# FFN and slot stage of an attention + FFN + soft-MoE kernel: eight chunks of 288 tokens become six of 384

**Profiler page.** How to read it: one execution, slowest core, us unless ns; L and a number is a source line. 1 busy time by engine, 2 the same in 40 slices (tenths; PEclk the granted TensorE clock), 3 DMA queues, 4 the chain that set the end, 5 groups by cost and what they waited for, 6 DMA issues and landing times.

```text
span 980.6 us, 18804 instructions
## 1 busy us (share of the span) xinstructions
PE 934.4 (95%) x7322; PEld 718.6 (73%) x7322; DVE 539.3 (55%) x1026; ACT 410.0 (42%) x817; POOL 362.3 (37%) x263
## 2 busy tenths in 40 slices
PE   3999999999999999998999999999999999999795
PEld 2665566665656555655999999999999999999432
DVE  6767666676767666756564444444434444443333
ACT  2655555555555555547443332332323332332202
POOL 1788877878788878788000000000000000000000
PEclk9999999999999999999999999999999999999898
DMA  6022112222122122203410000010000000058995
GB/s 228 28 72 73 44 55 74 74 74 72 51 73 71 28 73 74 90 1 108 130 44 2 1 2 1 17 72 1 1 1 2 1 2 1 1 199 296 374 405 208
DMA packets 36135, 76.45 MB, mean 78 GB/s; under 512 B 2896, under 2 KB 11216, under 8 KB 36048
## 3 DMA queue, kind: packets, MB, share of 16 engines
q1 hardware_dynamic: 36048, 75.26, 22.1%
HBM read 70.53 MB, written 4.72 MB: 77 GB/s over the span
## 4 chain that ended last, share of the span: by engine, by line
PE 82%; DVE 11%; issue 3%; POOL 1%; DMA 1%; ACT 1%; POOLq 0%; ACTq 0%; DVEq 0%
PE psum L523 12%; PE psum L509 9%; PE psum L590 8%; PE psum L572 7%; PE psum L573 7%; PE psum L574 7%; PE psum L592 7%; PE psum L591 7%; DVE mx L962 5%; PE psum L507 4%; PE psum L475 3%; DVE mx L969 2%; PE psum L667 2%; DVE rinv L988 2%; PE psum L435 2%
## 5 line engine op out<-in xcount | busy, mean ns | idle before, releaser
L1237 POOL TENSOR_TENSOR acc<-acc,pt 128x576 f32<-128x576 f32 x220 | 312.9, 1422 | 63.5 <-ACT pt L789 38.4
L789 ACT ACTIVATE pt<-psum 128x576 f32<-128x576 f32 x288 | 183.0, 651 | 134.8 <-PE psum L510 134.8
L509 PE MATMUL psum<-qs,kraw 64*128 64x288 f32 x576 | 183.0, 404 | 0.0
L510 PE MATMUL psum<-qs,kraw 64*128 64x288 f32 x576 | 182.9, 403 | 0.0
L962 DVE TENSOR_REDUCE mx<-psum 128x1 f32<-128x512 f32 x256 | 162.1, 677 | 18.6 <-PE psum L475 17.8
L590 PE MATMUL psum<-gh,W 128*128 128x288 f32 x512 | 157.8, 308 | 0.0
L523 PE MATMUL psum<-pt,vs 128*64 128x288 f32 x1152 | 153.6, 411 | 0.0
L573 PE MATMUL psum<-xl,W 128*128 128x288 f32 x512 | 151.0, 295 | 0.0
L592 PE MATMUL psum<-gh,W 128*128 128x288 f32 x512 | 151.0, 295 | 0.0
L572 PE MATMUL psum<-xh,W 128*128 128x288 f32 x512 | 151.0, 295 | 0.0
L574 PE MATMUL psum<-xh,W 128*128 128x288 f32 x512 | 150.7, 294 | 0.0
(11 more groups left out here) (128 smaller groups left out, 1447.5 us busy)
## 6 DMA issues: line engine op xcount, KB each, us to landing
ring<-in_w SPq DMA_DIRECT2D x32, 1024.0 KB, 8.1
qraw<-in_qT SPq DMA_DIRECT2D x16, 576.0 KB, 4.8
kraw<-in_kT SPq DMA_DIRECT2D x16, 576.0 KB, 3.7
vs<-in_v SPq DMA_DIRECT2D x16, 576.0 KB, 3.9
out<-ob SPq DMA_DIRECT2D x9, 512.0 KB, 5.0
wst<-in_w_in SPq DMA_DIRECT2D x16, 256.0 KB, 2.7
wst<-in_w_out SPq DMA_DIRECT2D x16, 256.0 KB, 3.0
sel<-in_selection SPq DMA_DIRECT2D x1, 96.0 KB, 7.1
```

The lines of the kernel that those rows point to most:

```text
L509: mm(lo, kraw[0:64, p % NB, keys], qs[0:64, p % NB, q], start=False, stop=True).then_inc(s_Ta, 1)
L510: mm(hi, kraw[64:P, p % NB, keys], qs[64:P, p % NB, q], start=False, stop=True).then_inc(s_Tb, 1)
L789: act.activation(pt[:, i % NPT, :, :], t_pair(("T", h, kt))[:, :, 0:HALF], ACT.Exp, scale=SCALE)\
L1237: pool.tensor_tensor(a, first, pt[:, i % NPT, :, :], ALU.add).then_inc(s_acc, 1)
```

**Timings so far.**

| what | value |
|---|---|
| time, median of 3 runs | 983.91 us (982.50 to 984.06) |
| profiled execution: time, span | 982.52 us, 980.6 us |
| TensorE products busy | 934.4 us, 95% of the span |
| VectorE (DVE) busy | 539.3 us, 55% |
| ScalarE (ACT) busy | 410.0 us, 42% |
| GpSimd (POOL) busy | 362.3 us, 37%, all of it in attention |
| chain that ended last | TensorE 82%, VectorE 11%, issue 3% |

**Task.**

```python
# attention: q,k,v of (4 batches, 8 heads, 1152, 64); queries are averaged in pairs -> 576 per head
scores = scale * q_pool @ k^T;  attn = softmax(scores);  x = attn @ v      # -> x of (2304, 512)
# FFN, w_in (512, 2048), w_out (2048, 512)
h = x @ w_in
g = where(h > 0, h, exp(min(h, 0)) - 1)
x = g @ w_out
# soft MoE, phi (512, 32): 8 experts of 4 slots, w1 (8, 512, 1024), w2 (8, 1024, 512)
logits = x @ phi                                   # (2304, 32)
d = softmax(logits over tokens);  slot_input = d^T @ x
slot_out[e] = max(slot_input[e] @ w1[e], 0) @ w2[e]
c = softmax(logits over slots);   out = c @ slot_out
```

**Modification.** The chunk `CH` of the FFN and slot stage becomes 3 x 128 = 384 tokens (before 288), so there are six chunks, and a slot transpose covers `TT` = 128 tokens (before 96). Attention keeps its halves of 288 queries, so a half whose tokens cross a chunk's border is normalized in two pieces. `gf` (the unrounded values) now shares its room with `gl`, so the exponential of a block waits for stage 2 of three blocks earlier (`s_y`) and not for `gl` of three blocks earlier; `lp` shares its room with `dT`. Some attention buffers change places, and the loads of the FFN weights wait for the last queries.

```diff
-    NCH = NT // HALF
+    CH = 3 * P
+    NCH = NT // CH
-    TT = HALF // 3
+    TT = CH // 3
-    NCT = NT // (4 * TT)
+    NCT = NT // CH
-    x = sb("x", [P, NCH, PB, HALF])
-    xh = sb("xh", [P, PB, HALF], F32R)
-    xl = sb("xl", [P, PB, HALF], F32R)
+    x = sb("x", [P, NCH, PB, CH])
+    xh = sb("xh", [P, PB, CH], F32R)
+    xl = sb("xl", [P, PB, CH], F32R)
...
-    g = sb("g", [P, NG, HALF])
-    gh = sb("gh", [P, NG, HALF], F32R)
-    gl = sb("gl", [P, NG, HALF], F32R)
+    gf, = overlay(("gf", [P, NG, CH], F32))
+    gl = sb("gl", [P, NG, CH], F32R)
+    gh = sb("gh", [P, NG, CH], F32R)
-    lp = sb("lp", [P, HALF])
-    lts = sb("lts", [3 * NS, HALF])
-    dT = sb("dT", [3 * NS, HALF])
+    lp, = overlay(("lp", [P, CH], F32))
+    dT = sb("dT", [P, CH])
+    lts = sb("lts", [3 * NS, CH])
...
+    def x_pieces(h):
+        at, end = h // 2 // PB * SQ + h % 2 * HALF, h // 2 // PB * SQ + (h % 2 + 1) * HALF
+        pieces = []
+        while at < end:
+            n = min(end, (at // CH + 1) * CH) - at
+            first = at - (end - HALF)
+            pieces.append((slice(first, first + n), x[:, at // CH, h // 2 % PB, at % CH:at % CH + n]))
+            at += n
+        return pieces
+
+    def halves_of(c):
+        last = CH * (c + 1) - 1
+        return 2 * (PB * (last // SQ) + PB - 1) + last % SQ // HALF + 1
...
+        sp.wait_ge(s_qs, NP)
         for f in range(NF):
...
-            o = h_bank(item)[:, 0:HALF]
+            o = h_bank(item)[:, 0:CH]
...
-                o = psum[:, Y_BANKS[t], 0:HALF]
+                o = psum[:, Y_BANKS[t], 0:CH]
...
-            for k in range(4):
+            for k in range(3):
                 for copy in range(3):
                     ins = mm(h_bank(item)[NS * copy:NS * copy + NS, k * TT:(k + 1) * TT],
-                             c_all[:, 4 * i + k, :], ident[0:TT, 0:TT], start=True, stop=True)
+                             c_all[:, 3 * i + k, :], ident[0:TT, 0:TT], start=True, stop=True)
...
                     if n >= NG:
-                        act.wait_ge(s_gl, n - NG + 1)
-                    act.activation(g[:, n % NG, :], h_bank(("H", c, f))[:, 0:HALF], ACT.Exp).then_inc(s_e, 1)
+                        act.wait_ge(s_y, n - NG + 1)
+                    act.activation(g(n), h_bank(("H", c, f))[:, 0:CH], ACT.Exp).then_inc(s_e, 1)
...
             if h < NH - 1:
                 dve.wait_ge(s_pv, KT * (h + 1))
-                dve.tensor_tensor(xp, psum[:, O_BANK, 0:HALF], rinv[:, :], ALU.mult).then_inc(s_o, 1)
+                for tokens, to in x_pieces(h):
+                    ins = dve.tensor_tensor(to, psum[:, O_BANK, tokens], rinv[:, tokens], ALU.mult)
+                ins.then_inc(s_o, 1)
```

More of the change, by code:

```diff
@@ L57, in soft_moe_kernel @@
     EPS = 1e-9
-    assert D == 64 and KT == 9 and HALF == 288 and SQ % P == 64 and NT == NCH * HALF
+    assert D == 64 and KT == 9 and HALF == 288 and SQ % P == 64 and NT == NCH * CH
     ctx = ExitStack()
@@ L89, in soft_moe_kernel @@
                         ("cT", [3 * NS, NT], F32R))
-    x = sb("x", [P, NCH, PB, HALF])
-    xh = sb("xh", [P, PB, HALF], F32R)
-    xl = sb("xl", [P, PB, HALF], F32R)
+    x = sb("x", [P, NCH, PB, CH])
+    xh = sb("xh", [P, PB, CH], F32R)
+    xl = sb("xl", [P, PB, CH], F32R)
     W_EARLY = 6
-    (_, kraw, qs, nmT, pt, vs, acc, khr, qhr, bdq, qraw, onesel, nm2, mx, rinv) = overlay(
+    (_, kraw, qs, nmT, pt, vs, acc, khr, qhr, bdq, onesel, rinv, nm2, mx, qraw) = overlay(
         ("early_weights", [P, W_EARLY * 4 * 512], F32),
@@ L106, in soft_moe_kernel @@
         ("bdq", [P, 2, P], F32R),
-        ("qraw", [P, 2, SQ], F32),
         ("onesel", [P, P], F32R),
+        ("rinv", [P, HALF], F32),
         ("nm2", [P, 2, 5, 65], F32),
         ("mx", [P, 2, 5, 2, 3], F32),
-        ("rinv", [P, HALF], F32))
+        ("qraw", [P, 2, SQ], F32))
     NG, NST = 3, 3
@@ L135, in soft_moe_kernel @@
         ("so_wide", [P, 2, DM], F32))
-    yT, y = overlay(("yT", [P, PB, HALF], F32), ("y", [TT, 3, DM], F32))
+    yT, y = overlay(("yT", [P, PB, CH], F32), ("y", [TT, 3, DM], F32))
     wst = sb("wst", [P, NST, 2, 512])
@@ L249, in soft_moe_kernel, with g @@
             pairs += 1
+    def g(n):
+        return gf[:, n % NG, :]
+    def x_pieces(h):
[10 more added lines that the diff above has]
+        return 2 * (PB * (last // SQ) + PB - 1) + last % SQ // HALF + 1
     def r_bank(item, k=0):
@@ L322, in soft_moe_kernel @@
     NPIECE = number(1, 1, 3) + 1
-    SLOT, W_AT, W_TILE = 4 * EF, (NCH + 2) * PB * HALF, 4 * 512
+    SLOT, W_AT, W_TILE = 4 * EF, (NCH + 2) * PB * CH, 4 * 512
     slots = []
@@ L329, in soft_moe_kernel @@
         f = min((last - W_AT) // W_TILE, NF - 1)
-        if last < W_AT - 2 * PB * HALF:
-            slots.append((-1.0, k, (s_xl, last // (PB * HALF) + 1)))
+        if last < W_AT - 2 * PB * CH:
+            slots.append((-1.0, k, (s_xl, last // (PB * CH) + 1)))
         elif SLOT * k < W_AT:
@@ L604, in slot_item @@
                 for t in range(PB):
-                    ins = mm(o[NS * t:NS * t + NS, 0:HALF], phis[:, t, :], yT[:, t, :], start=True, stop=True)
+                    ins = mm(o[NS * t:NS * t + NS, 0:CH], phis[:, t, :], yT[:, t, :], start=True, stop=True)
             elif kind == "LT":
@@ L609, in slot_item @@
                 pe.wait_ge(s_lp, c + 1)
-                ins = mm(o[0:3 * NS, 0:HALF], add4[:, :], lp[:, :], start=True, stop=True)
+                ins = mm(o[0:3 * NS, 0:CH], add4[:, :], lp[:, :], start=True, stop=True)
             elif kind == "LTR":
@@ L803, in read_last_products @@
             act.wait_ge(s_pv, KT * NH)
-            act.copy(x[:, NCH - 1, PB - 1, :], psum[:, O_BANK, 0:HALF]).then_inc(s_last, 1)
+            (tokens, to), = x_pieces(NH - 1)
+            act.copy(to, psum[:, O_BANK, tokens]).then_inc(s_last, 1)
         def weights_hi(f):
@@ L816, in split_x @@
         def split_x(c):
-            act.wait_ge(s_o, 2 * (PB * (c // 2) + PB - 1) + c % 2 + 1)
+            act.wait_ge(s_o, halves_of(c))
             if c:
@@ L855, in hidden_hi @@
                 act.wait_ge(s_y, n - NG + 1)
-            act.copy(gh[:, n % NG, :], g[:, n % NG, :]).then_inc(s_gh, 1)
+            act.copy(gh[:, n % NG, :], g(n)).then_inc(s_gh, 1)
         def read_y(c):
@@ L863, in read_y @@
                 act.wait_ge(s_wl, NF)
-            act.copy(yT[:, 0:2, :], psum[:, Y_BANKS[0]:Y_BANKS[1] + 1, 0:HALF]).then_inc(s_ya, 1)
+            act.copy(yT[:, 0:2, :], psum[:, Y_BANKS[0]:Y_BANKS[1] + 1, 0:CH]).then_inc(s_ya, 1)
         def read_parts(c):
@@ L868, in read_parts @@
             if c:
-                act.wait_ge(s_H, h_at[("LT", c - 1)] + 1)
-            act.copy(lp[:, :], h_bank(("LP", c))[:, 0:HALF]).then_inc(s_lp, 1)
+                act.wait_ge(s_H, h_at[("DTR", c - 1)] + 1)
+            act.copy(lp[:, :], h_bank(("LP", c))[:, 0:CH]).then_inc(s_lp, 1)
         def slot_exp(c):
@@ L879, in slot_exp @@
                 act.wait_ge(s_srun, 2 * (c - 1))
-            act.activation(dT[:, :], lts[:, :], ACT.Exp, bias=new,
+            act.activation(dT[0:3 * NS, :], lts[:, :], ACT.Exp, bias=new,
                            accum_out=slot_st[:, 2 + c % 2:3 + c % 2]).then_inc(s_d, 1)
@@ L928, in _ @@
             act.wait_ge(s_x1, 4 * piece(CT_PIECE)[0] + piece(CT_PIECE)[2] + 1)
-            act.copy(cT[:, i * 4 * TT:(i + 1) * 4 * TT], h_bank(item)[0:3 * NS, 0:4 * TT]).then_inc(s_cth, 1)
+            act.copy(cT[:, i * CH:(i + 1) * CH], h_bank(item)[0:3 * NS, 0:CH]).then_inc(s_cth, 1)
         act.wait_ge(s_H, h_at[("SO", 0)] + 1)
@@ L991, in normalize @@
             dve.wait_ge(s_rec, 2 * (h + 1))
-            xp = x[:, 2 * (h // 2 // PB) + h % 2, h // 2 % PB, :]
             if h < NH - 1:
                 dve.wait_ge(s_pv, KT * (h + 1))
-                dve.tensor_tensor(xp, psum[:, O_BANK, 0:HALF], rinv[:, :], ALU.mult).then_inc(s_o, 1)
+                for tokens, to in x_pieces(h):
+                    ins = dve.tensor_tensor(to, psum[:, O_BANK, tokens], rinv[:, tokens], ALU.mult)
+                ins.then_inc(s_o, 1)
             else:
                 dve.wait_ge(s_last, 1)
-                dve.tensor_tensor(xp, xp, rinv[:, :], ALU.mult).then_inc(s_o, 1)
+                (tokens, to), = x_pieces(h)
+                dve.tensor_tensor(to, to, rinv[:, tokens], ALU.mult).then_inc(s_o, 1)
         def weights_lo(f):
@@ L1048, in hidden_lo @@
             dve.wait_ge(s_gh, n + 1)
[L1049 to L1052, removed]
+            dve.tensor_tensor(gl[:, n % NG, :], g(n), gh[:, n % NG, :].bitcast(F32), ALU.subtract).then_inc(s_gl, 1)
         def slot_max(c):
@@ L1059, in slot_max @@
                 dve.wait_ge(s_H, h_at[("LTR", c - 1)] + 1)
-            lt = h_bank(item)[0:3 * NS, 0:HALF]
+            lt = h_bank(item)[0:3 * NS, 0:CH]
             dve.tensor_copy(lts[:, :], lt).then_inc(s_lt, 1)
@@ L1125, in _ @@
                 if f < NF:
-                    gb = g[:, n % NG, :]
+                    gb = g(n)
```

(8 more changed lines are left out.)

**Estimate beforehand.** The prediction took TensorE's issue of products to bound the FFN. FFN products -8.9 us, slot sets -9.1 us and +1.5 us given back sum to -16.5 us, giving 967.4 us, range 963.5 to 971.5.

**After the run.** Run time went down by 1.3%.

The changed kernel takes 970.89 us (median of 4 runs, 970.04 to 971.23) against 983.98 us for the kernel before on the same chip (4 runs): 13.1 us less, ratio 0.9866 with a 95% interval of 0.9849 to 0.9883. The forecast was 967.4 us with a range of 963.5 to 971.5; the time lies in its upper end, 0.6 us inside its bound, and 3.4 us of the forecast gain did not come.

What follows compares the result with a forecast made beforehand.

Steps and rivals of the forecast that it cites:

- slot, attention and last-chunk terms: Slot work between FFN products 9.1 us less; about 0.8 us given back in attention, about 0.7 us after the last chunk.
- TensorE bounds the stage: FFN: TensorE is never idle, one product per 131.6 ns; longer ACT and VectorE operations and later exponentials have slack.
- The FFN products save 8.9 us: FFN: 3072 products of 131.6 ns (404.3 us) become 2304 of 171.6 ns (395.4 us), with 11.6 ns each not columns.
- the check: 512-column first product: 0.34 us less 0.11 us surcharge is about 0.23 us, near 213 + 11.6 ns, so 11.6 is fixed.
- The two slot sets save 9.1 us: Between FFN products: seven sets of 5.2 us become five, each perhaps 0.25 us longer; 36.4 to 27.3 us.
- Attention gives back 0.8 us: Attention: half of the normalizations become two VectorE operations and the first split grows; about 0.8 us lost.
- Behind the last chunk 0.7 us: After the last chunk: bare slot work, 0.77 us y copy and steps behind it grow up to a third; about +0.7 us.
- Nothing for the experts and the output: Experts and output: 0 us change forecast; expert weights find their room no later than before.
- The strongest way to slower: FFN: if 0.34 us is the 512-column product's steady cost, 384 columns take about 0.22 us, kernel about 1080 us; slower 0.03.
- the FFN term: FFN products: fewer, wider products take 395.4 us where they took 404.3 us, 8.9 us less.

**Why the prediction was right in direction and within its range, and where its slot, attention and last-chunk terms missed.**

The main cause of the 13.1 us: TensorE issues back to back through the whole FFN at a granted clock of 1.00, so the kernel gains what is taken from its row of products. 3072 products of 288 columns became 2304 of 384, the same columns in all, and a product costs 11 to 14 ns beyond its columns in this range of widths: 3072 x 132.9 ns less 2304 x 173.3 ns is 9.0 us. Beside it two of seven sets of slot products (a chunk's logits, transposes and slot sums) between the FFN products fell away: 7 x 4.67 us less 5 x 5.27 us is 6.4 us. About 2 us were given back in attention and behind the last chunk. That TensorE's row is what counts was shown by adding to it: the changed kernel with two of its five slot sets issued twice took 6.2 us more (ratio to the kernel before 0.9929 against 0.9866), and with one FFN product in three cut in two, 41 us more. That the width and not the number of chunks sets the cost of a product was shown by six chunks with products of 288 columns: 131.8 ns, where the kernel before had 132.9. That the rest of the change makes nothing faster was shown by the kernel before with the shared buffers, their waits and the new order alone (ratio 0.9989, interval 0.9975 to 1.0003; its chunks are 55.69 us apart as before) and by the changed kernel with the expert weights loaded some 29 us later (971.81 us, where it had 970.89).

Point by point:

- **TensorE bounds the stage, and the longer work of VectorE and ScalarE and the later exponentials hide behind it.** Right. No wait of TensorE shows in the FFN after the change until the last chunk is done, and the kernel with the new waits alone was not slower.
- **The FFN products save 8.9 us, because 11.6 ns of each are not columns.** The sum is right (9.0 us), with both paces a little low: 131.6 and 171.6 ns were forecast, 132.9 and 173.3 ns measured. The errors (4.0 and 3.9 us over all products) cancel in the difference. The reason holds only for the widths in question: with a width for each chunk the part beyond the columns was 11.2 to 14.0 ns from 256 to 384 columns, but about 18 ns at 512, and below 256 columns a floor of 112 ns takes over. The two starts of a 512-column product in attention, by which the forecast checked that the 11.6 ns are fixed, are read to 0.01 us (0.34 less 0.11 us, 0.23 us) and can't tell 225 from 231 ns; in a row of such products one costs 231. For a step to 512 columns the check would have misled.
- **The two slot sets save 9.1 us.** This is the term that missed: 6.4 us. Two errors make up the 2.7 us. First, a set was taken to grow by 0.25 us for its 384 columns, an estimate; it grows by 0.60 us (the logits' two products alone go from 0.62 to 0.78 us and from 0.48 to 0.65 us), which over five sets is 1.75 us. Second, the price of a set before is what a chunk's 55.70 us leave after 384 products: with 131.6 ns for a product 5.2 us, with 132.9 ns 4.67 us. The 131.6 ns came from 152 products in a stretch of 20 us, a count that includes products started before the stretch. An error of 1% in the product is an error of 11% in what is left over; it stands in the seven sets before and in the five after, so two sets' worth of it, 1.0 us, is left in the difference. The same cancelling hid the first error in the price of a set after: 5.45 us was forecast, 5.27 us measured.
- **Attention gives back 0.8 us.** It gave 1.2 us in the profiles: the first FFN product starts at 473.76 us and not at 472.56. ScalarE's first rounding of x takes 1.47 us where it took 1.15, in the stretch where its exponentials feed the sums of GpSimd, and there the delay grows from 0.5 to 1.2 us. The kernel before with the shared buffers and the new order alone has the first 0.5 us too (473.09 us). But these differences are hardly larger than those between profiles: with six chunks the same attention ended between 473.5 and 474.7 us in seven profiles. How much belongs to the halves that are normalized in two pieces wasn't tried by itself.
- **Behind the last chunk 0.7 us.** Somewhat small: the time from the start of the last FFN product to the first expert product went from 11.3 to 12.2 us, 0.9 us more, the y copy alone from 0.77 to 0.97 us. The forecast left out that TensorE's granted clock can fall in this stretch, where TensorE is no longer full: it was 0.88 before and 1.00 after. In profiles where it was alike (0.76 to 0.79) the stretch took 12.1 us with eight chunks and 13.0 to 13.1 us with six, 1.0 to 1.1 us more.
- **Nothing for the experts and the output.** Not shown to be wrong: they took 1.2 us more in the profile after, but without any change of theirs between 55.2 and 57.5 us in seven profiles with six chunks, and 55.6 and 57.7 us in two with eight.
- **The strongest way to slower, a cost per column that doubles beyond 288 columns (384 at 0.22 us).** It did not happen: 384 cost 173.3 ns. Of the 0.34 us seen at the first 512-column product 0.11 us was the surcharge of a first product, and 0.23 us its cost in a row.

That the time fell inside the range is owed to the FFN term, which was right. The slot, attention and last-chunk terms all erred towards a larger gain, and a time 0.6 us longer would have left the range; in so far its size was lucky.

"TensorE: Matmul & The Clock Gate" in the Trainium skill, section "LDWEIGHTS (loading the stationary operand)", gives a load's time as its columns over 1.2 GHz, 107 ns for 128 columns; if the loads run one after the other, products that each bring their own weights can't follow each other faster by it, and the floor of 111.5 to 112 ns measured in rows of 192 and 224 columns lies about 5 ns above it. The same page, section "Back-to-back issue gap", gives the gap of an isolated product as its columns over 2.4 GHz and 2.5 ns more; by that, 768 products fewer would be worth 1.9 us. In the row of loads and products here the measured part is 11 to 14 ns, and it decides. What makes up the difference (the load that goes with each product, or the float32 rounded operands) no run here tells apart.

**What to carry to other kernels.**

Where TensorE is never idle, price a product from two starts far apart in the timeline, with the columns set apart from the rest, and never from a count in a window; anything that is derived by taking hundreds of products from a long period carries their error many times over. Price the growth of the small work item by item too: here it was the larger miss. Wider products are then worth the part that isn't columns, here about 13 ns each between 256 and 384 columns, and small work between them is worth its own time and a surcharge for each interruption (0.11 us at the next product alone, 0.18 us in all on average over a set's eight items). Don't go below the width at which the floor of 112 ns takes over, between 224 and 256 columns here: cutting products of 384 columns in two cost four times what the fixed part foretold.

**What the runs showed of the hardware that was not expected.**

- In a row, the FFN's products with a 128 x 128 load each do not come closer than 111.5 to 112 ns, the same at 192 and at 224 columns; two starts of 192 columns right behind a product of 384 stand 0.09 us apart.
- The part beyond the columns is not one number: 11.2 ns at 304 columns, 14.0 at 352, about 18 at 512, at a granted clock of 1.00.
- Behind the FFN, where TensorE no longer is full, its granted clock falls to 0.50, which is the 1.2 GHz level, for some microseconds, and not at the same place in each profile. With six chunks the bare slot work took 12.2 us in the two profiles where the clock stayed at 1.00 in it, and 13.0 to 13.1 us in the five where its mean was 0.76 to 0.79.
- The experts and the output took between 55.2 and 57.5 us in seven profiles with six chunks (in one the expert weights came later) and 55.6 and 57.7 us in two with eight; a difference of a microsecond there, as between the two profiles of before and after, says nothing.
